# Dot products of the gate packed into a tile's first half-steps, and block-diagonal fp32 scores for the second six chunks

## The diff under test

In a tile that routes and attends, the dots of the 14 half-steps (1, 3, 1, 3, ...) become those of 12 (2, 4, 1, 4, 1, 3, ...), and `route_a` runs at the end of f = 12 instead of f = 13; `route_b` stays at f = 14. Tile 11, which attends no more, keeps its plan. The scores of chunks 6 to 11, which are made during tile 0, are formed as those of chunks 0 to 5 are: q is laid out block-diagonally ahead of the launch (the order of the data only), and four plain fp32 products of 64 columns give finished scores. Their hi and lo parts, stage A and the sum of the halves fall away. In tile 0 the order of the stages changes too, and the weight splits from the fifth half-step on come in pairs at odd half-steps.

```diff
-        DOTS_BY = {True: [0], False: [0]}
-        for attend, by in DOTS_BY.items():
-            for f in range(RANK_AT[attend]):
-                by.append(min(by[-1] + (3 if f % 2 or not attend else 1), DOTS))
+        ROUTE_AT = {True: 12, False: 8}
+        DOTS_AT = {True: (2, 4, 1, 4, 1, 3, 1, 3, 1, 3, 1, 3), False: (3,) * 9}
+        DOTS_BY = {attend: [0, *itertools.accumulate(per_step)] for attend, per_step in DOTS_AT.items()}
...
+        def splits_at(f):
+            if f < 4:
+                return [EARLY + f]
+            return range(EARLY + f - 1, min(EARLY + f + 1, JOBS)) if f % 2 else []
...
 # SyncE, load_qk
-                if not (isinstance(n, int) and n < CPT + SLOTS):
-                    sp.wait_ge(qk_split, 2 * (n - SLOTS - CPT + 1))
-                sp.dma_start(qk_raw[:, z, :], qk[bass.ds(n, 1), :, :]).then_inc(qk_in[z], 16)
+                if isinstance(n, int) and n < 2 * CPT + SLOTS:
+                    if n >= CPT + SLOTS:
+                        sp.wait_ge(scores_done, n - SLOTS + 1)
+                else:
+                    sp.wait_ge(qk_split, 2 * (n - SLOTS - 2 * CPT + 1))
+                if isinstance(n, int) and n < 2 * CPT:
+                    sp.dma_start(qk_raw[:, z, 0:6 * P], second_qk_rows[n - CPT, :, :]).then_inc(qk_in[z], 16)
+                else:
+                    sp.dma_start(qk_raw[:, z, :], qk[bass.ds(n, 1), :, :]).then_inc(qk_in[z], 16)
...
 # GpSimd
-                        if stage == "A":
+                        if stage == "A" and i > 0:
                             lo_of_qk(CPT * (i + 1) + c, c)
...
 # TensorE, attention
+                if stage == "B" and n < 2 * CPT:
+                    pe.wait_ge(qk_in[c % SLOTS], 16 * (c // SLOTS + 1))
+                    pe.wait_ge(exp_done, n)
+                    for j in range(4):
+                        mm = pe.matmul(s_ps[:, j * CHUNK:(j + 1) * CHUNK], qk_raw[:, c % SLOTS, j * P:(j + 1) * P],
+                                       qk_raw[:, c % SLOTS, 4 * P + j * CHUNK:4 * P + (j + 1) * CHUNK], start=True, stop=True)
+                    mm.then_inc(scores_done, 1)
...
 # ScalarE: stage A and the copy of stage B only for n >= 2 * CPT
+                    scores = probs[:, c % 2, :, :] if n >= 2 * CPT else whole_scores
                     for h in range(4):
-                        last = act.activation(probs[:, c % 2, h, :], probs[:, c % 2, h, :], ACT.Exp,
+                        last = act.activation(probs[:, c % 2, h, :], scores[:, h, :], ACT.Exp,
...
-                    order = {1: "AgCDB", FT - 1: "DgCAB"}.get(f, "CgBAD")
+                    order = {1: "AgCDB", FT - 1: "DgCAB"}.get(f, "CgBAD" if route else "CDgBA")
...
-                    if not route and EARLY + f < JOBS:
-                        split(EARLY + f)
+                    for job in splits_at(f) if not route else ():
+                        split(job)
...
 # VectorE
+                if stage == "B" and n < 2 * CPT:
+                    dve.wait_ge(scores_done, n + 1)
+                    dve.tensor_reduce(row_max[:, :], whole_scores, AX.X, ALU.max).then_inc(max_done, 1)
...
-                    order = "DCBg" if f == FT - 1 else "CgBD"
+                    order = "DCBg" if f == FT - 1 else "CgBD" if route else "CDgB"
...
-                    if route and f < RANK_AT[attend]:
+                    if route and f < len(DOTS_AT[attend]):
                         dots(i - 1, DOTS_BY[attend][f], DOTS_BY[attend][f + 1])
...
-                    if route and f == RANK_AT[attend] - 1:
+                    if route and f == ROUTE_AT[attend]:
                         route_a(i - 1)
```

More of the change, by code:

```diff
@@ L1 @@
+import itertools
 from contextlib import ExitStack
@@ L15, with chunked_attention_moe @@
 P = 128
-def chunked_attention_moe(nc, first_qk_rows, first_v_rows, qk, v, w_in, w_out, moe_s, moe_b, gate_rows, gate_cols_in, w1, w2, out):
+def chunked_attention_moe(nc, first_qk_rows, first_v_rows, second_qk_rows, qk, v, w_in, w_out, moe_s, moe_b, gate_rows, gate_cols_in, w1, w2, out):
     CHUNK = 64
@@ L209, in chunked_attention_moe @@
         turned_probs = t_ps[:, 0:2 * P].rearrange("p (J n) -> p J n", J=2)
+        whole_scores = s_ps[:, 0:4 * CHUNK].rearrange("p (j t) -> p j t", j=4)
         first_s = [bank[:, 0:4 * CHUNK] for bank in (s_ps, y_ps[0])]
@@ L316, in chunked_attention_moe @@
         RANK_AT = {True: 14, False: 9}
-        DOTS_BY = {True: [0], False: [0]}
-        for attend, by in DOTS_BY.items():
-            for f in range(RANK_AT[attend]):
-                by.append(min(by[-1] + (3 if f % 2 or not attend else 1), DOTS))
-            assert by[-1] == DOTS
+        ROUTE_AT = {True: 12, False: 8}
+        DOTS_AT = {True: (2, 4, 1, 4, 1, 3, 1, 3, 1, 3, 1, 3), False: (3,) * 9}
+        DOTS_BY = {attend: [0, *itertools.accumulate(per_step)] for attend, per_step in DOTS_AT.items()}
+        assert all(by[-1] == DOTS for by in DOTS_BY.values())
         def stages(f):
@@ L554, in lo_of_qk @@
             def lo_of_qk(n, c):
-                pool.wait_ge(qk_hi, 2 * (n - CPT) + 1)
+                pool.wait_ge(qk_hi, 2 * (n - 2 * CPT) + 1)
                 pool.tensor_tensor(q_stack, qk_raw[:, c % SLOTS, 0:4 * P], q_stack.bitcast(F32),
                                    ALU.subtract).then_inc(qk_split, 1)
-                pool.wait_ge(qk_hi, 2 * (n - CPT) + 2)
+                pool.wait_ge(qk_hi, 2 * (n - 2 * CPT) + 2)
                 pool.tensor_tensor(k_rest, qk_raw[:, c % SLOTS, 4 * P:8 * P], k_hi.bitcast(F32),
@@ L698, in attention @@
             def attention(stage, n, c):
-                if stage == "B":
-                    pe.wait_ge(qk_split, 2 * (n - CPT + 1))
+                if stage == "B" and n < 2 * CPT:
[5 more added lines that the diff above has]
+                    mm.then_inc(scores_done, 1)
+                elif stage == "B":
+                    pe.wait_ge(qk_split, 2 * (n - 2 * CPT + 1))
                     pe.wait_ge(x_ready, n if c == 0 else n - 1)
-                    if not (isinstance(n, int) and n == CPT):
-                        pe.wait_ge(scores_summed, n - CPT)
+                    if n == 2 * CPT:
+                        pe.wait_ge(exp_done, n)
+                    else:
+                        pe.wait_ge(scores_summed, n - 2 * CPT)
                     for j in range(4):
@@ L719, in attention @@
                     pe.wait_ge(x_ready, n)
-                    pe.wait_ge(scores_summed, n - CPT + (1 if c == CPT - 1 else 2))
+                    if n >= 2 * CPT:
+                        pe.wait_ge(scores_summed, n - 2 * CPT + (1 if c == CPT - 1 else 2))
                     for x in range(2):
@@ L980, in attention @@
                 loads = CPT // SLOTS * (j - 1) + c // SLOTS + 1
-                if stage == "A":
+                if stage == "A" and n >= 2 * CPT:
                     act.wait_ge(qk_in[z2], 16 * loads)
@@ L985, in attention @@
                     keep(k_hi, qk_raw[:, z2, 4 * P:8 * P]).then_inc(qk_hi, 1)
-                if stage == "B":
+                if stage == "B" and n >= 2 * CPT:
                     act.wait_ge(scores_done, n + 1)
@@ L1197, in attention @@
                     last.then_inc(probs_kept, 1)
-                if stage == "B":
-                    dve.wait_ge(scores_kept, n - CPT + 1)
+                if stage == "B" and n < 2 * CPT:
+                    dve.wait_ge(scores_done, n + 1)
+                    dve.tensor_reduce(row_max[:, :], whole_scores, AX.X, ALU.max).then_inc(max_done, 1)
+                elif stage == "B":
+                    dve.wait_ge(scores_kept, n - 2 * CPT + 1)
                     for x, xs in enumerate(halves):
@@ L1202, in attention @@
                     last.then_inc(scores_summed, 1)
-                    dve.wait_ge(scores_summed, n - CPT + 1)
+                    dve.wait_ge(scores_summed, n - 2 * CPT + 1)
                     dve.tensor_reduce(row_max[:, :], probs[:, c % 2, :, :], AX.X, ALU.max).then_inc(max_done, 1)
@@ L1536, in lay_out @@
     k_first = k_first.transpose(0, 3, 5, 1, 2, 4).reshape(first, 128, 256)
+    second = slice(first, 2 * first)
+    q_second = inputs["q"].reshape(b, 2, 4, chunks, 64, d).transpose(0, 3, 1, 5, 2, 4).reshape(b * chunks, 2, d, 4, 64)[second]
+    k_second = inputs["k"].reshape(b, 2, 4, chunks, 64, d).transpose(0, 3, 1, 5, 2, 4).reshape(b * chunks, 128, 256)[second]
+    q_second_blocks = np.zeros((first, 2, d, 4, 2, 64), inputs["q"].dtype)
+    for x in range(2):
+        q_second_blocks[:, x, :, :, x, :] = q_second[:, x]
     w_in = inputs["moe_w_in"].reshape(2, 2, 2, d, -1, 256)
@@ L1541, in lay_out @@
         "first_v": plain(v_blocks.reshape(first, 128, 512)),
+        "second_qk": plain(np.concatenate([q_second_blocks.reshape(first, 128, 512), k_second], axis=2)),
         "qk": plain(np.concatenate([turned(inputs["q"]), turned(inputs["k"])], axis=2)),
```

## The program it belongs to

```python
# q, k, v: (8, 8, 576, 64); attention inside chunks of 64 tokens
scores = scale * q_c @ k_c.T
attn = exp(scores - max(scores)); attn /= attn.sum(-1) + 1e-9
x = (attn @ v_c)                      # laid out as 4608 tokens x 512
# dense layer
g = s * relu(x @ w_in) ** 2 + b       # w_in 512 x 2048
x2 = g @ w_out                        # w_out 2048 x 512
# routed layer, 8 experts
skip = x2 @ w_skip; logits = x2 @ w_gate      # 9 dot products per token
e = argmax(logits); gate = softmax(logits)[e]
out = x2 + (skip > 0) * gate * (relu(x2 @ w1[e]) @ w2[e])
```

## Where the time went without the edit

| from the profile before | value |
|---|---|
| time of the profiled execution, its span | 1333.28 us, 1331.5 us |
| busy: TensorE, VectorE, ScalarE, GpSimd | 1308.4, 929.7, 803.4, 379.2 us |
| scores of chunks 0 to 5, plain fp32, 64 columns (L676) | 315 ns for one matmul |
| scores of later chunks, fp32r, 256 columns (L706), up to 190 us | 297 ns for one matmul |
| hi part of g (L975), lo part of g (L1265) | 526 ns, 622 ns |
| dot product with its accumulator read (L1286) | 807 ns, 297 times |
| lo parts of q and of k on GpSimd (L557, L560) | 1302 ns, 1637 ns |

### Profiler output for the unedited kernel

One profiled execution on the slowest core, in us unless ns is written; L12 is line 12 of the kernel. 1 busy time (PEld: TensorE's weight loads), 2 busy tenths in 40 slices (PEclk: granted clock), 3 DMA queues, 4 the chain that ended last, 5 costly groups with the idle time before them and its releaser, 6 DMA issues.

```text
span 1331.5 us, 20832 instructions
## 1 busy us (share of the span) xinstructions
PE 1308.4 (98%) x6926; PEld 1151.4 (86%) x6926; DVE 929.7 (70%) x2177; ACT 803.4 (60%) x1801; POOL 379.2 (28%) x342
## 2 busy tenths in 40 slices
PE   9999999999999999999999999999999999999999
PEld 8888989898998989899898989988887878888887
DVE  4886979788797978879797987977649772322322
ACT  5886757577685857667585766745538652222222
POOL 5652323232332324233232323311111111111111
DMA  7522303031130303113130311233729641111110
GB/s 289 181 92 81 123 25 123 29 119 49 50 112 27 119 28 119 48 53 111 37 111 25 121 46 52 80 130 82 255 60 325 233 148 47 40 46 39 47 39 27
DMA packets 61578, 125.45 MB, mean 94 GB/s; under 512 B 11848, under 2 KB 20296, under 8 KB 61360
## 3 DMA queue, kind: packets, MB, share of 16 engines
q1 hardware_dynamic: 44496, 89.76, 20.1%
q10 hardware_dynamic: 10880, 20.97, 4.6%
q0 software_dynamic: 6112, 13.56, 3.3%
HBM read 99.93 MB, written 27.08 MB: 95 GB/s over the span
## 4 chain that ended last, share of the span: by engine, by line
PE 94%; DVE 3%; issue 2%; ACT 1%; ACTq 0%; DVEq 0%
PE h_ps L742 30%; PE y_ps L757 29%; PE y_ps L868 12%; PE h_ps L854 11%; PE pair_ps L723 4%; PE pair_ps L706 2%; PE pair_ps L862 2%; DVE weights_lo L1259 1%; PE t_ps L713 1%; PE t_ps L840 1%; PE h_ps L668 1%; DVE g_lo L1265 0%; DVE weights_lo L1250 0%; PE pair_ps L676 0%; PE y_ps L676 0%
## 5 line engine op out<-in xcount | busy, mean ns | idle before, releaser
L742 PE MATMUL h_ps<-rows_t_hi,weights_lo 128*128 128x384 f32 (+1 forms) x772 | 260.9, 338 | 0.0
L742 PE MATMUL h_ps<-rows_t_hi,weights_hi 128*128 128x384 f32 (+1 forms) x772 | 260.2, 337 | 0.0
L742 PE MATMUL h_ps<-rows_t_lo,weights_hi 128*128 128x384 f32 (+1 forms) x772 | 258.9, 335 | 0.0
L1286 DVE SCALAR_TENSOR_TENSOR products<-scratch,wide 128x512 f32<-128x512 f32 x297 | 239.6, 807 | 7.4
L1049 ACT ACTIVATE scratch<-h_ps 128x384 f32<-128x384 f32 x192 | 94.3, 491 | 227.8 <-PE h_ps L742 225.7
L757 PE MATMUL y_ps<-weights_hi,g_lo 128*128 128x512 f32 x576 | 228.0, 396 | 1.4 <-DVE g_lo L1265 1.4
L757 PE MATMUL y_ps<-weights_lo,g_hi 128*128 128x512 f32 x576 | 226.5, 393 | 0.0
L757 PE MATMUL y_ps<-weights_hi,g_hi 128*128 128x512 f32 x576 | 225.6, 392 | 0.0
L1265 DVE TENSOR_TENSOR g_lo<-scratch,g_hi 128x384 fp32r<-128x384 f32 x192 | 119.4, 622 | 84.6 <-ACT g_hi L975 82.3
L975 ACT ACTIVATE rows_t_hi<-pair_ps 64x256 fp32r<-64x256 f32 (+2 forms) x195 | 86.0, 441 | 117.5 <-PE pair_ps L862 113.9
L742 PEld LDWEIGHTS h_ps<-rows_t_hi,weights_lo 128*128 128x128 f32 x772 | 145.1, 188 | 12.0 <-DVE rows_t_lo L1219 4.2
(11 more groups left out here) (185 smaller groups left out, 2463.7 us busy)
## 6 DMA issues: line engine op xcount, KB each, us to landing
qk_raw<-in_qk SPq DMA_DIRECT2D x66, 512.0 KB, 3.3
expert_raw<-in_w ACTq DMA_DIRECT2D x30, 512.0 KB, 6.0
expert_raw<-in_w SPq DMA_DIRECT2D x22, 512.0 KB, 6.2
out<-scratch SPq DMA_DIRECT2D x12, 768.0 KB, 3.7
x_rows<-scratch SPq DMA_DIRECT2D x12, 768.0 KB, 5.6
v_raw<-in_v SPq DMA_DIRECT2D x66, 128.0 KB, 2.1
scratch<-in_w ACTq DMA_DIRECT2D x10, 512.0 KB, 5.2
wide<-in_w_out SPq DMA_DIRECT2D x7, 512.0 KB, 4.6
```

Source lines behind the costliest of these rows:

```text
L742: mm = pe.matmul(h_ps[f % 2][:, begin:end], w[:, f // PAIR, kt, fs], x[:, z, kt, begin:end], start=kt == 0 and n == 0, stop=kt == KT - 1 a ...
L1286: dve.scalar_tensor_tensor(products[:, :], x2_sb[:, t, :], 1.0, gate_w[:, e, :], ALU.mult, ALU.mult, accum_out=logits[:, t, e:e + 1]).then ...
```

## Expected

TensorE was taken to bound the dense part, so only its waits could go: 1332.5 - 14.0 - 6.3 = 1312.2 us, given as 1313 because a little may come back, range 1309.5 to 1319.

## Measured

Change in run time: -0.88%.

The changed kernel takes 1321.01 us (1319.67 to 1321.8, four runs) beside 1332.24 us for the kernel before: a ratio of 0.9912 (0.9894 to 0.9929). It gains 11.2 us, where 19 were forecast (1332.2 - 1313), and lies above the range of the prediction.

A forecast was written before the change was run, and what follows sets the result against it.

The forecast's parts named there:

- The main cause of the gain: Stage D, half-step 14, tiles 1 to 10: ten TensorE waits of 1.16 us go, each with 0.24 restart; 14.0 us.
- routing, moved a half-step ahead: Tiles 1 to 10: earlier route_a frees VectorE for the probabilities' lo part some 2 us sooner, covering the 1.16 us wait.
- the added dots in the first half-steps are free: Early half-steps: four dots of 0.7 us and g's lo part, about 3.5 us, fit a half-step of 4.2 to 4.9.
- The term of tile 0: Tile 0: four score waits (4.4 us), four restarts of 0.24 and 1 us for waits on g go; 6.3 us.
- 1 us at g: At the start: TensorE's waits on g shrink by 1 us, counted within the 6.3 us.
- the new products at no extra cost: Tile 0 scores: the new products are four again and cost about the same on TensorE.
- The strongest way to a slower time: Three half-steps in ten tiles: packed dots delay g's lo part or softmax by 0.69 us; 28 us lost, 1340; slower 0.02.

## Looking back

### Why the prediction was right in direction and wrong in size

The changed kernel took 1321.0 us, and 1313 were forecast, with 1319 as the upper bound.

**The main cause of the gain was right.** It was forecast that the ten waits of 1.16 us at the last chunk's product of probabilities and v (stage D), one in each of tiles 1 to 10, would go, each with 0.24 us of restart. All ten went. Tiles 2 to 10 took 75.9 us each instead of 77.1, which is 11.2 us; 12.6 were forecast for these nine. The whole kernel gained 11.2 us too, since what tile 0 and the start gained (4.1 and 0.6 us) was lost again in tile 1 (3.1) and from tile 11 on (1.0). The 0.15 us a tile that are missing show in part in tile 2, where one stage D takes 0.80 us instead of 0.71. With the new plan of dots and routing alone, and tile 0 as it was, the kernel took 1322.75 us beside 1332.27.

**What ended them was put down to the wrong half of the edit.** The prediction named routing, moved a half-step ahead. With routing put back to half-step 13 and the dots still packed, the kernel took 1320.1 us and the ten waits stayed away: it is enough that no dots stand in half-steps 12 and 13. Part of each wait was not the number of operations at all. In the kernel before, one small operation of `route_a` ran into GpSimd's lo part of v and took 0.61 us, in each of these ten tiles; in the kernel after it takes 0.18 to 0.19. By the order of VectorE's operations that is 0.4 us of the 1.16; it was not tried by itself. The two lines are from tile 1 of the kernel before (start, duration):

```profile
175.37 0.74 POOL L566 TENSOR_TENSOR v_lo<-v_raw,v_hi 128x256 fp32r<-128x256 f32 x1 [9.00 <-ACT v_hi L975]
175.54 0.61 DVE L1305 TENSOR_TENSOR onehot<-expert_no,first 128x24 f32<-128x24 f32 x1
```

**The step that failed most: that the added dots in the first half-steps are free.** The prediction counted four dots of 0.7 us and a lo part of g, 3.5 us, against a half-step of 4.2 to 4.9, and so put their cost at nothing. In tile 1 they cost 4.5 us: it took 76.4 us where 71.9 were forecast (73.3 before, less its own wait and restart of 1.4). VectorE's dots and lo parts of g take 0.69 and 0.56 us alone, but 1.62 to 1.66 while GpSimd forms the lo parts of q and k in the same half-steps. TensorE then waited 2.1 us in one piece, and ran at about half its clock for some 3.5 us (granted clock 0.62 and 0.53 in two windows of 2 us; nine matmuls in 3.50 us instead of 2.08). With GpSimd's operations for the first three of tile 1's six chunks cut to an eighth of their columns and all dots kept, tile 1 took 71.84 us and the kernel 1315.68 us; with one dot moved from half-step 0 to half-step 2 of tile 1, 73.03 and 1316.71 us. That the loss has nothing to do with the changes in tile 0 is shown by the kernel without them, with the new plan of dots and routing alone, where tile 1 took 76.34 us too. The stretching was there to be read in the kernel before: tile 1's second lo part of g took 1.63 us in it. In tiles 2 to 10 VectorE starts the dots earlier against TensorE (in tile 1 ScalarE forms the bias first, 0.69 us, and VectorE's keeping of x2 ends 0.9 us behind the begin of TensorE's next y products, in tile 2 0.15 us), and meets GpSimd less. It meets it there too: in tile 2 of the kernel after a lo part of g took 1.64 us and a dot 1.81, and TensorE did not wait. That the later start alone makes tile 1 the exception was not tried.

**The term of tile 0 was too large by 2.2 us.** Forecast were 6.3 us, from the four waits of 4.4 us, their restarts and 1 us at g, with the new products at no extra cost. The waits went, but the four plain fp32 products of a chunk are eight matmuls in the trace and take 0.84 us where the four fp32r ones take 0.47. Six chunks cost 6 x 0.37 = 2.2 us, and 6.3 - 2.2 = 4.1 is what tile 0 gained, in the kernel after (78.24 to 74.16 us) and in the kernel with only its scores, stage order and weight splits changed (74.13 us; that kernel took 1328.92 us). That the sum meets it to the tenth is in part luck: the y products behind such a group took 2.13 us instead of 2.05, some 0.5 us in all, and the waits that went besides the four, 0.69 us for a lo part of g and 0.23 for the probabilities, had restarts of their own, which the 1 us did not count apart. The profile before had the number of matmuls, 48 for the 24 products of the first six chunks:

```profile
L676 PE MATMUL pair_ps<-first_raw 128*128 128x64 f32 x24 | 3.8, 315 | 0.0
L676 PE MATMUL y_ps<-first_raw 128*128 128x64 f32 x24 | 3.8, 315 | 0.0
```

**The rest.** From tile 11 on the kernel after took 1.0 us more. That stretch lay between 456.3 and 458.5 us in the eight profiled executions, without order by kernel, and the start between 27.7 and 29.6 us; neither is put down to the change. The strongest way to a slower time, stalls from the packed dots at three half-steps of each of ten tiles (28 us), named the right kind of loss, VectorE late for a chunk's softmax. It counted on one dot of 0.69 us more, not on stretched operations, and the loss came at one place of one tile.

The sum: the forecast terms are 14.0 + 6.3 = 20.3 us. Less 4.5 in tile 1, 2.2 in tile 0 and 1.4 in tiles 2 to 10, with 0.6 more at the start and 1.0 less from tile 11 on, this gives 11.8 us, by which the two profiled executions differ (1331.5 and 1319.7 us). The medians differ by 11.2.

### What to carry to other kernels

The work that is to fill a gap in an engine's schedule is priced with the durations that it has beside the other engines' work: read the longest record of a group, not its mean, and see which engine was busy at that moment. Work packed into an early half-step can hit another engine's operations in the one tile whose start differs, so look at the first pass by itself. And count a product in matmul records, not in lines of the program.

### What the runs showed of the hardware

- VectorE's operations with two inputs in SBUF were held while GpSimd worked: a dot took 1.66 and 1.81 us instead of 0.69, a lo part of g 1.62 to 1.64 instead of 0.56. Each ended shortly behind the end of a GpSimd operation, a dot by 0.54 us (108.78 + 1.66 = 110.44 against 108.48 + 1.42 = 109.90), a lo part of g by 0.41 (114.73 + 1.64 = 116.37 against 114.54 + 1.42 = 115.96). A dot that began before GpSimd's operation, at 108.06, kept its 0.68 us. With GpSimd's operations cut to 64 columns, the same dots and lo parts took 0.69 and 0.56 again.
- Operations with an input in PSUM kept their time: in the kernel after, the sum of the scores' halves took its usual 0.85 us at 116.29, with GpSimd at work from 115.92 to 117.52, and so did the reduction with one input, in SBUF, behind it (0.42 us at 117.18). One input is no safeguard for every operation, though: in the kernel before, the addition of a constant to 128x4 elements (`row_sum_eps`, L1209) took 0.43 us at 121.83 instead of 0.17, with GpSimd at work until 122.24. The Trainium skill, "GPSIMD Engine Reference", Specifications, has GpSimd's SBUF interfaces shared with VectorE, with contention for VectorE instructions that have two SBUF inputs. The trace agrees for the dots and the lo parts of g; 1.66 against 0.69 us is its price here.
- Waits of 0.9, 1.16 and 1.70 us (the last in tile 0 of the kernel before) left TensorE's granted clock at 1.00. One of 2.1 us was followed by 0.62 and 0.53 in the next two windows of 2 us in the kernel after, and by 0.70 and 0.50 with the new plan of dots alone.
- A plain fp32 product of 64 columns left two matmul records and took 0.21 us (0.84 / 4); an fp32r product of 256 columns left one and took 0.12 (0.47 / 4).
